# Sines of two units in a row, and a convolution split around the first operand tile

### Which function is being tuned?

```python
def _attn_ref(x, weight):            # softmax over 7 taps of each of 8 heads, then a causal convolution
    out = np.einsum('hk,bskhg->bshg', w, x_unf)
def _moe_ref(x, w_theta, w_tok_r, w_tok_i, w_ch):
    theta = x @ w_theta
    zr, zi = x * np.cos(theta), x * np.sin(theta)
    y = np.einsum('ts,bsd->btd', w_tok_r, zr) + np.einsum('ts,bsd->btd', w_tok_i, zi)   # 4224 x 4224 each
    u = x + y
    return u + np.maximum(u @ w_ch, 0.0)
def _moe2_ref(x, U, V, w_ch1, w_ch2):
    h = x.transpose(0, 2, 1) @ U @ V
    u = x + h.transpose(0, 2, 1)
    return u + np.maximum(u @ w_ch1, 0.0) @ w_ch2
```

### What was edited?

The change acts on the start of the program only. ScalarE copies the weights of stage 1 (`w_hi(1)`) before the first `turn`, takes the sines of units 1 and 2 one behind the other, and copies the second convolution after the last piece of operand 0. VectorE forms the products of unit 2 before the low part of piece 1. TensorE runs four taps of the second convolution ahead of stage 0 and the other three behind the nine matmuls of piece k = 0; stage 0 takes its matmuls in plain order. The second convolution goes to bank 6, theta and x of unit 0 to banks 1 and 2, and x of unit 2 to bank 7.

```diff
--- before.py
+++ after.py
@@ -439,10 +439,13 @@
             return sines_1 if m == 1 else sines
 
         def theta_bank(m):
-            return psum[:, {1: 3, 2: 5}.get(m, 6), 0:GW]
+            return psum[:, {0: 1, 1: 3, 2: 5}.get(m, 6), 0:GW]
 
         def x_bank(m):
-            return psum[:, {1: 4, 2: 2}.get(m, 7), 0:GW]
+            return psum[:, {0: 2, 1: 4}.get(m, 7), 0:GW]
+
+        def conv_bank(n):
+            return psum[:, 6 * n, 0:GW]
 
 
         @block.sync
@@ -661,7 +664,7 @@
             def copy_conv(n):
                 act.wait_ge(conv_ready, n + 1)
                 to = attn[:, 2] if n == 0 else attn_1[:, 0]
-                nc.scalar.activation(to, bank[n][:, 0:GW], ACT.Copy).then_inc(attn_ready, 1)
+                nc.scalar.activation(to, conv_bank(n), ACT.Copy).then_inc(attn_ready, 1)
 
             act.wait_ge(soft, 4)
             nc.scalar.activation(tap[:], tap[:], ACT.Exp).then_inc(soft_exp, 1)
@@ -674,17 +677,17 @@
             nc.scalar.activation(sines[:, 0, 0:1], tap[:, 0, 0:1], ACT.Sin).then_inc(table_ready, 1)
             w_hi(0)
             copy_conv(0)
+            w_hi(1)
             turn(0)
             turn(1)
             sin(0)
             turn(2)
             piece_hi(0, 0)
+            sin(1)
+            sin(2)
+            piece_hi(0, 1)
+            piece_hi(0, 2)
             copy_conv(1)
-            sin(1)
-            piece_hi(0, 1)
-            sin(2)
-            piece_hi(0, 2)
-            w_hi(1)
             for r in range(KC):
                 piece_hi(1, r)
 
@@ -1015,8 +1018,8 @@
             piece_lo(0, 0)
             angles(2)
             products(1)
+            products(2)
             piece_lo(0, 1)
-            products(2)
             piece_lo(0, 2)
             w_lo(1)
             for r in range(KC):
@@ -1256,20 +1259,22 @@
                     last = nc.tensor.transpose(x[:, t * P:(t + 1) * P], src[:, t, rows], ident[:])
                 last.then_inc(theta_ready, 1)
 
-            def conv_pe(n):
+            def conv_pe(n, steps):
                 t, window = (2, 0)[n], (x_win, x_win_1)[n]
-                pe.wait_ge(x_loaded[n], 16)
-                for k in range(TAPS):
+                for k in steps:
+                    if k == 0:
+                        pe.wait_ge(x_loaded[n], 16)
                     pe.wait_ge(diag_ready, TAPS * n + k + 1)
-                    last = mm(bank[n][:, 0:GW], diag[n][:, k], window[:, t, k:k + GW], start=(k == 0),
+                    last = mm(conv_bank(n), diag[n][:, k], window[:, t, k:k + GW], start=(k == 0),
                               stop=(k == TAPS - 1))
-                last.then_inc(conv_ready, 1)
-
-            conv_pe(0)
+                    if k == TAPS - 1:
+                        last.then_inc(conv_ready, 1)
+
+            conv_pe(0, range(TAPS))
             pe.wait_ge(const_loaded, 16)
             for r in range(KC):
                 theta(0, r)
-            conv_pe(1)
+            conv_pe(1, range(4))
 
             for s, (c, q, g) in enumerate(STAGES):
                 for n in range(1, GP):
@@ -1285,9 +1290,9 @@
                 pe.wait_ge(wl_ready, s + 1)
                 z, slot, n = z_op[o % ZRING], s % WRING, width(g)
                 order = [(k, j) for k in range(KC) for j in range(TP)]
-                if s == 0:
-                    order = [(0, 0), (0, 1), (1, 0), (1, 1), (0, 2), (1, 2), (2, 0), (2, 1), (2, 2)]
                 for k, j in order:
+                    if s == 0 and (k, j) == (1, 0):
+                        conv_pe(1, range(4, TAPS))
                     if pieced and j == 0:
                         pe.wait_ge(zl_ready, KC * o + k + 1)
                     if s >= 2 and (k, j) == (0, 0):
@@ -1295,10 +1300,6 @@
                             pe.wait_ge(acc_free, EVACS[s - 2])
                         if s - 2 < PER:
                             pe.wait_ge(touched, TOUCHES[s - 2])
-                    if s == 0 and (k, j) == (0, 1):
-                        pe.wait_ge(attn_ready, 2)
-                    if s == 0 and (k, j) == (0, 2):
-                        pe.wait_ge(product, 2 * KC)
                     rows = slice(j * P, (j + 1) * P)
                     to = bank[TP * (s % 2) + j][:, 0:n]
                     zh, zl, wh, wl = z[:, 0, k, rows], z[:, 1, k, rows], w_h[:, slot, k, 0:n], w_l[:, slot, k, 0:n]
```

### Where does the old version spend its time?

One profiled execution on the slowest core, in us unless ns is written; L12 is line 12 of the kernel. 1 busy time (PEld: TensorE's weight loads), 2 busy tenths in 40 slices (PEclk: granted clock), 3 DMA queues, 4 the chain that ended last, 5 costly groups with the idle time before them and its releaser, 6 DMA issues.

```text
span 2726.7 us, 35816 instructions
## 1 busy us (share of the span) xinstructions
PE 2712.8 (99%) x14519; PEld 2544.8 (93%) x14519; DVE 2137.1 (78%) x2451; ACT 1035.7 (38%) x1392; POOL 195.3 (7%) x228
## 2 busy tenths in 40 slices
PE   8999999999999999999999999999999999999999
PEld 7999999999999999999999999999999889999999
DVE  6888987888789788788887887997767886666665
ACT  6544333333333333333333333333332444444433
POOL 0101001001011011010010010110110000000000
PEclk9999999999999999999999999999999999999999
DMA  5979768678677687696686786875873000100000
GB/s 196 211 184 227 171 202 200 154 206 198 173 202 183 178 203 177 185 220 160 192 204 165 201 199 169 206 183 175 209 165 100 35 3 20 40 29 31 29 31 35
DMA packets 102659, 412.62 MB, mean 151 GB/s; under 512 B 10688, under 2 KB 29152, under 8 KB 102368
## 3 DMA queue, kind: packets, MB, share of 16 engines
q0 software_dynamic: 31680, 151.40, 31.5%
q1 hardware_dynamic: 70816, 258.94, 27.1%
HBM read 371.37 MB, written 38.93 MB: 150 GB/s over the span
## 4 chain that ended last, share of the span: by engine, by line
PE 99%; DVE 1%; ACT 0%; issue 0%; DMA 0%; DVEq 0%; SPq 0%; ACTq 0%
PE bank L1306 24%; PE bank L1308 24%; PE bank L1307 24%; PE bank L1402 2%; PE bank L1405 2%; PE bank L1406 2%; PE bank L1421 2%; PE bank L1403 2%; PE bank L1428 2%; PE bank L1404 2%; PE bank L1427 2%; PE bank L1422 2%; PE bank L1423 2%; PE bank L1250 2%; PE bank L1256 1%; PE bank L1251 1%
## 5 line engine op out<-in xcount | busy, mean ns | idle before, releaser
L1306 PE MATMUL bank<-w_h,z_op 128*128 128x448 f32 (+1 forms) x3465 | 1233.6, 356 | 3.6 <-DVE z_op L947 2.6
L1308 PE MATMUL bank<-w_h,z_op 128*128 128x448 f32 (+1 forms) x3465 | 1227.2, 354 | 0.0
L1307 PE MATMUL bank<-w_l,z_op 128*128 128x448 f32 (+1 forms) x3465 | 1227.1, 354 | 0.0
L598 ACT ACTIVATE w_h<-w_raw 128x1344 fp32r<-128x1344 f32 (+1 forms) x385 | 485.7, 1262 | 1064.2 <-PE bank L1308 928.1
L1306 PEld LDWEIGHTS bank<-w_h,z_op 128*128 128x128 f32 x3465 | 651.4, 188 | 46.0 <-DVE z_op L947 3.0
L1308 PEld LDWEIGHTS bank<-w_h,z_op 128*128 128x128 f32 x3465 | 651.3, 188 | 41.4
L1307 PEld LDWEIGHTS bank<-w_l,z_op 128*128 128x128 f32 x3465 | 651.5, 188 | 40.4
L959 DVE TENSOR_TENSOR w_l<-w_raw,w_h 128x1344 fp32r<-128x1344 f32 (+1 forms) x385 | 566.7, 1472 | 62.4 <-ACT w_h L598 61.9
L573 POOL DMA_DIRECT2D w_raw<-in_w_tok x220 | 192.8, 898 | 1862.0 <-DVE w_l L959 1122.6
L1178 DVE SCALAR_TENSOR_TENSOR hid_l<-bank,hid_h 128x384 fp32r<-128x384 f32 x264 | 147.2, 558 | 175.2 <-ACT hid_h L823 172.0
L995 DVE TENSOR_TENSOR Y<-Y,bank 128x1344 f32<-128x1344 f32 (+1 forms) x105 | 154.5, 1471 | 103.7 <-PE bank L1308 102.9
(11 more groups left out here) (148 smaller groups left out, 2920.9 us busy)
## 6 DMA issues: line engine op xcount, KB each, us to landing
w_raw<-in_w_tok SPq DMA_DIRECT2D x220, 672.0 KB, 4.4
w_raw<-in_w_tok POOLq DMA_DIRECT2D x220, 672.0 KB, 6.7
z_raw<-z_out SPq DMA_DIRECT2D x85, 576.0 KB, 6.7
z_out<-zf SPq DMA_DIRECT2D x65, 384.0 KB, 6.2
x_win<-in_xin SPq DMA_DIRECT2D x22, 585.0 KB, 6.2
out<-res SPq DMA_DIRECT2D x21, 576.0 KB, 2.8
v_raw<-in_v SPq DMA_DIRECT2D x11, 144.0 KB, 3.2
w_raw<-in_w SPq DMA_DIRECT2D x1, 1536.0 KB, 6.8
```

What stands on the lines that cost most here:

```text
L598: nc.scalar.activation(w_h[:, s % WRING, :, 0:n], w_raw[:, SLOT[s], :, 0:n], ACT.Copy).then_inc(wh_ready, 1)
L1306: mm(to, zh, wh, start=(k == 0 and not goes_on), stop=False, skip_group_check=goes_on)
L1307: mm(to, zh, wl, start=False, stop=False, skip_group_check=goes_on)
L1308: last = mm(to, zl, wh, start=False, stop=(k == KC - 1), skip_group_check=goes_on)
```

### How fast was the old version?

| | before |
|---|---|
| time, median of 3 runs | 2728.41 us (2728.18 to 2730.16) |
| profiled execution: time, span | 2728.5 us, 2726.7 us |
| TensorE matmul busy | 2712.8 us, 99% of the span |
| VectorE busy | 2137.1 us, 78% |
| ScalarE busy | 1035.7 us, 38% |
| chain that ended last | TensorE 99%, VectorE 1% |
| stage matmul, warm issue interval | 0.207 us |
| weight copy on ScalarE (L598), mean | 1262 ns |

### Did it help?

The edit hardly moved the run time (-0.13%).

The changed kernel takes 2725.05 us (median of 20 runs, 2723.98 to 2727.77) against 2728.85 us for the kernel before (20 runs, 2727.80 to 2730.16): ratio 0.9987, 95% interval 0.9981 to 0.9993, that is 3.8 us less, between 1.9 and 5.2.

The account below looks back on a forecast made before the run. TensorE was taken to bound almost the whole span, so only stage 0's end could move: 33.1 to 29.8, 3.3 us less, about 3.2 kept, giving 2725.2 us, range 2723.8 to 2727.4.

Parts of the forecast that it names:

- the price of the clock: Start, stage 0: if the clock drops to half all the same, about 1.3 us are lost and 2 remain.
- the chain shortens by about 3 us: Start, theta, sines and products on ScalarE and VectorE: last product ends at 25.45, before at 28.40.
- The last subtraction: End of stage 0: at 0.207 us a matmul it ends at 29.8, against 33.1, 3.3 us less.
- a charge of 0.2 us: Start: weight copy ahead of turn 0 delays the chain from 14.80 to about 15.0; unit 2's angles end near 22.95, not 22.75.
- two things that held the chain: Before the change: convolution copy ahead of unit 1's sines; units 1 and 2 one whole round apart; last product 28.40.
- The full clock: Stage 0: four taps to 20.6, k=0 matmuls to 23.6, three taps to 25.5, TensorE hardly idle, so full clock.
- little is given back: After stage 0: stage 1 weights ready by 28.2, loads move with the stores; about 3.2 us of 3.3 stay.
- The case for a slower time: Earlier main phase meets late weight loads and a half clock together: 2729.5 us; chance of slower 0.01.

### Why was the prediction right?

The forecast was 2725.2 us, 3.2 us less; measured were 2725.05 us, 3.8 us less in one set of runs and 3.4 in another. The trace puts 3.31 us of it into the changed stretch, the start up to stage 1 (the second of the large block products, stage 0 being the first): stage 1 began 19.95 us behind the first theta matmul before the change and 16.64 after it.

The main cause is the place of one ScalarE call, the 0.49 us copy of the second convolution, together with the banks that let TensorE do without it. Before, ScalarE had to wait for the convolution's last tap and make this copy before it could take the sines of unit 1, whose angles had been ready for some 3.9 us (19.05 against 22.96 us in the trace), 1.87 us of which ScalarE stood idle; they start 2.3 us earlier now, 7.64 instead of 9.98 us behind the first theta matmul. With banks, stage order and everything else as in the changed kernel and all taps ahead of stage 0, this one copy put back in front of the sines moved stage 1 from 16.60 to 20.07 us and the time to 2728.44 us, no better than the kernel before beside it (2727.87). The copy's move with the old banks and the old order of stage 0 is worth as little: stage 0 then writes the bank that the copy has to read, TensorE waits 3.15 us for it, and stage 1 starts at 19.91. Both are needed: beside the new order of the sines, the copy's move alone brought 0.04 us and the banks alone nothing (0.12 us later than before).

The gain has two terms. With the wait of the kernel before filled by idle matmuls, and the weights of stage 1 in time, the granted clock stayed at 1.00 and stage 1 began at 18.64: 1.31 us are the clock, which had stood at 0.51 for 3 us behind that wait. The other 18.64 - 16.64 = 2.00 us are the chain of sines and products itself. Filling the wait of the kernel with the copy in front in the same way moved stage 1 from 20.07 to 18.67: 1.40 us for the clock and 2.07 for the chain.

Point by point:

- That TensorE waited on the chain of sines and products and then ran at half clock was right, and so was the price of the clock, put at 1.3 us and measured at 1.31 and 1.40. It was the wait of 2.65 us ahead of the second operand piece that cost the clock: with it filled, the shorter one ahead of the third (0.29 us) was left and the clock stayed at 1.00. The Trainium skill ("TensorE: Matmul & The Clock Gate", Part 1) says that the clock falls when TensorE is idle for long and comes back only with sustained work; the traces agree: 0.51 behind a wait of 2.65 us, 0.53 behind one of 3.40, and 1.00 once the wait was filled.
- That the chain shortens by about 3 us was right: the last product fell from 15.41 to 12.30 us behind the first theta matmul.
- The last subtraction mixed two marks. It took 29.8 us, where 18 matmuls behind the restart bring TensorE to stage 1, from 33.13, where ScalarE's copy of stage 0's sums began; TensorE itself had begun stage 1 at 32.93. So the sum gives 3.1 us and not 3.3. That the trace shows 3.31 all the same is in part luck: a charge of 0.2 us that did not come (next point) made up for it.
- The early weight copy was charged with 0.2 us on the chain. That term was not there: ScalarE's first step on theta, the rounding to whole turns, started 1.82 us behind the first theta matmul both before and after, and with the weight copy put back stage 1 began at 16.68.
- The forecast named two things that held the chain, the copy ahead of the sines of unit 1 and the units 1 and 2 following each other one whole round apart, and gave neither a share. With operand piece 1 split into its high and low part between the sines of the two units again, the last product came 1.37 us later, but stage 1 only 0.2 us, since TensorE had the matmuls of piece 1 to do meanwhile. The order of the sines is a small part; the copy in front of them was the large one.
- The full clock was expected because the split convolution leaves TensorE hardly idle. The outcome was right (TensorE waited 0.85 us ahead of the first piece and 0.34 ahead of the second), the reason not needed: with all seven taps of the convolution ahead of stage 0, TensorE idled 1.46 us, the clock stayed at 1.00, and stage 1 began at 16.60.
- That little is given back was right. From the theta of the next group on, the rest of the program took 2677.03 us before and 2676.62 and 2676.63 in two traces after, so nothing was given back where 0.1 us had been expected.
- The case for a slower time, late weights and a half clock together, did not come: in the changed kernel VectorE ended the weights of stage 1 at 27.42 us, 1.7 us before they were used.

### What carries over to other kernels?

In an engine's list an instruction is worth what the queue behind it waits, not what it lasts: a 0.49 us copy that waits for another engine belongs behind the work that is ready, and its buffer must be one that nobody needs before the copy. The Trainium skill ("PSUM — Partial Sum Buffer", Summary: rules for kernel authors) advises to let a bank be read while matmuls write another one; the trace agrees, with the copy out of bank 6 at 25.27 us beside matmuls of piece 1 into other banks from 25.32 on. With one bank for both, the program has to make stage 0 wait for the copy, and TensorE stood 3.15 us. Before a wait on TensorE is priced, add the clock that is lost behind it, here 1.3 us on a wait of 2.65 us, and before a chain is shortened further, see what TensorE still has to do while it runs.

### What did the runs show of the hardware?

The stage matmuls have two paces at the same granted clock of 1.00. The timeline of the changed kernel has nine of them in 44.02 - 42.16 = 1.86 us (206.7 ns each), that of its repeat nine in 42.72 - 40.90 = 1.82 us (202 ns by these rounded starts, 202.7 over forty):

```profile
42.16 0.37 PE L1307 MATMUL bank<-w_h,z_op 128*128 128x448 f32 x1
...
44.02 0.37 PE L1307 MATMUL bank<-w_h,z_op 128*128 128x448 f32 x1
```

```profile
40.90 0.36 PE L1307 MATMUL bank<-w_h,z_op 128*128 128x448 f32 x1
...
42.72 0.36 PE L1307 MATMUL bank<-w_h,z_op 128*128 128x448 f32 x1
```

It is one program, so the pace is not set by the code. In the stretches looked at it changed only where TensorE had waited or had done the fp32 matmuls of a theta unit in between, and over the four stages at the start the slow pace costs 0.3 to 0.4 us. In the kernel before, the slow pace came back from 96 to 108 us, in the changed one it did not; that is some 0.2 of the 0.4 us by which the spans differ behind the changed stretch. What sets the pace is open.

The start ahead of all changes scatters too. TensorE's first taps run at about half pace (weight loads 0.64 us apart, later 0.3), and they leave it at different times. The timeline of weight loads, of the repeat of the changed kernel and of the one with the weight copy put back:

```profile
5.80 0.50 PEld L1268 LDWEIGHTS bank<-x_win,diag 128*128 128x128 f32 x2 [5.80 <-DMA x_win<-in_xin]
...
11.08 0.34 PEld L1268 LDWEIGHTS bank<-x_win,diag 128*128 128x128 f32 x1 [0.30 <-issue]
11.72 1.21 PEld L1268 LDWEIGHTS bank<-x_win,diag 128*128 128x128 f32 x4 [0.30 <-issue]
```

```profile
5.71 0.50 PEld L1268 LDWEIGHTS bank<-x_win,diag 128*128 128x128 f32 x2 [5.71 <-DMA x_win<-in_xin]
...
8.44 0.34 PEld L1268 LDWEIGHTS bank<-x_win,diag 128*128 128x128 f32 x1 [0.30 <-issue]
9.07 2.53 PEld L1268 LDWEIGHTS bank<-x_win,diag 128*128 128x128 f32 x8 [0.30 <-ACT diag L675]
```

The step comes at 11.72 us in one and at 9.07 in the other, with starts 0.09 us apart, and the first theta matmul follows at 13.38 and 12.32. The Trainium skill ("TensorE: Matmul & The Clock Gate", Part 1) says that the number of slow matmuls at the start differs from run to run; the trace agrees. The clock column does not show this pace; for the repeat of the changed kernel it reads 1.00 from 5.9 to 8 us, where the weight loads are 0.64 us apart:

```profile
5.90:8.00 2.10, 2.10 (x4) 1.19 (x5) 2.10 (x6) 2.10 (x9) 0.00 (x0) 1.00 0.87 305
```

The scatter of 1 us in the start is nearly a third of the whole effect, which is why the start was measured from the first theta matmul and not from the span.
